# Mask rows from PSUM, fillers, later dots and a matmul fold in a clustered-attention chain

## What was changed

- Head 0 and head 1 get their mask rows by copies from the transposed mask in PSUM (ScalarE those of q, VectorE those of k). The separate transposes of head 0 and the DMAs of head 1 go.
- Fillers (products into an unused place) stand ahead of and behind the transposes of the first mask.
- The second half of the dots of unit 1 comes behind step 0 instead of ahead of it; the transposes of its mask come behind step 2; GpSimd weighs its hits.
- ScalarE takes a square root ahead of the first wait, which loads the table.
- The fold is a matmul with two stacked 64x64 identities, which adds the halves; VectorE multiplies by the reciprocal denominators as it stores, and GpSimd's scaling goes. The blocks folded by GpSimd come behind heads 5, 6, 9, 10, 13 and 14 instead of 5, 7, 9, 11, 13 and 14.

```diff
+        def turned_rows(j, tp):
+            at = tp * 4 * C + j * 2 * C
+            return ps[at:at + C, 7, 0:HALF].rearrange("p (a c) -> p a c", a=R)
...
-                for i in (2 * j, 2 * j + 1):
-                    own = x[:, b, :, BLOCKS[i] * D:(BLOCKS[i] + 1) * D]
-                    by_row = rden[:, 2 * i + b, :, :].rearrange("p a r -> p (a r)")
-                    nc.gpsimd.tensor_tensor(own, own, by_row.unsqueeze(2).broadcast_to([P, NT, D]),
-                                            ALU.mult).then_inc(x_scaled, 1)
...
+                    pool.wait_ge(hit_done, 2)
+                    nc.gpsimd.tensor_tensor(hit_w[:, :, :], hit[:, :, :],
+                                            first_src.unsqueeze(1).broadcast_to([P, 4 * NT, C]),
+                                            ALU.mult).then_inc(hit_w_done, 1)
...
+            act.wait_ge(cen_cleared, 1)
+            nc.scalar.activation(cen_n[:, 4:5], cen_b[:, 0, 0:1], ACT.Sqrt)
...
+            def place_q_rows(n):
+                act.wait_ge(mask_turned, n + 1)
+                for tp in range(2):
+                    nc.scalar.activation(mask_place(q2[n], tp), turned_rows(0, tp), ACT.Copy,
+                                         scale=float(BIG ** 0.5)).then_inc(q_rows_placed, 1)
+
+            place_q_rows(0)
             store_mask(0)
             exponent(0, 0, 0)
-            for t in range(2):
+            for t in range(3):
                 step(0, 0, t)
+            place_q_rows(1)
+            step(0, 0, 3)
             store_mask(1)
-            act.wait_ge(mask_stored, 2)
-            for tp in range(2):
-                nc.scalar.dma_start(as_f32(mask_place(k2[1], tp)),
-                                    as_f32(rows_of(1, 1, tp))).then_inc(k2_masked[1], 16)
-            for t in range(2, 4):
-                step(0, 0, t)
...
             def store_x(n, s, a, i):
+                dve.wait_ge(rden_done, 2 * n + a + 1)
                 dve.wait_ge(fold_ready, AHEAD + 2 * n + a + 1)
                 at = BLOCKS[i] * D
-                nc.vector.tensor_reduce(x[:, s, R * a:R * a + R, at:at + D],
-                                        ps[:, o_bank(n, a), 0:HALF].rearrange("p (r e d) -> p r d e", r=R, e=2),
-                                        axis=AX.X, op=ALU.add).then_inc(x_stored, 1)
+                nc.vector.tensor_tensor(x[:, s, R * a:R * a + R, at:at + D],
+                                        ps[:, o_bank(n, a), 0:R * D].rearrange("p (r d) -> p r d", r=R),
+                                        rden[:, a, :].unsqueeze(2).broadcast_to([P, R, D]),
+                                        ALU.mult).then_inc(x_stored, 1)
...
+            place_k_rows(0)
             for t in range(2):
                 minimum(0, 0, t)
+            step(0, 0, 0)
             largest_dot(1)
             hits(1)
-            step(0, 0, 0)
-            weigh_hits(1)
+            step(0, 0, 1)
             first_hit(1)
             masks(1)
-            for t in range(1, 4):
-                step(0, 0, t)
+            step(0, 0, 2)
+            place_k_rows(1)
+            step(0, 0, 3)
...
                 pe.wait_ge(o_stored, 2 * n + a + 1)
                 for r in range(R):
-                    last = nc.tensor.transpose(ps[:, o_bank(n, a), r * P:(r + 1) * P], o_s[:, r * P:(r + 1) * P],
-                                               ident)
+                    last = nc.tensor.matmul(ps[:, o_bank(n, a), r * D:(r + 1) * D], o_s[:, r * P:(r + 1) * P], fold,
+                                            start=True, stop=True)
                 last.then_inc(fold_ready, 1)
...
-            for j in range(2):
-                turn_rows(j)
+            keep_busy(4)
             turn_mask(0)
+            keep_busy(3)
             scores(0, 0, 0)
             scores(0, 0, 1)
             dots(1, 0)
+            step(0, 0, 0)
             dots(1, 1)
-            step(0, 0, 0)
             step(0, 0, 1)
+            step(0, 0, 2)
             turn_mask(1)
-            step(0, 0, 2)
             step(0, 0, 3)
```

More of the change, by code:

```diff
@@ L50 @@
 ROW_LAG = 2
-FOLD_AT = (5, 7, 9, 11, 13, 14)
 RAW_OUT = 4
@@ L67, in sb @@
             return stack.enter_context(nc.sbuf_tensor(name, [P] + shape, dt))
-        cst = sb(main, "cst", [P + C])
+        cst = sb(main, "cst", [P + D + C])
         ident = cst[:, 0:P]
-        first_src = cst[:, P:P + C]
+        fold = cst[:, P:P + D]
+        first_src = cst[:, P + D:P + D + C]
         ln = sb(main, "ln", [B * NT, 11])
@@ L121, in build @@
         den = sb(att, "den", [2, R])
-        rden = sb(att, "rden", [NH, 2, R])
+        rden = sb(att, "rden", [2, R])
         dot_max = sb(att, "dot_max", [4 * NT])
@@ L197, in build @@
         low_ready = sem("low_ready")
-        x_stored, x_scaled = sem("x_stored"), sem("x_scaled")
+        x_stored = sem("x_stored")
         mask_ready = sem("mask_ready")
@@ L207, in build @@
         q2_first, k1_first, k2_first = sem("q2_first"), sem("k1_first"), sem("k2_first")
-        rows_turned = sem("rows_turned")
         q_rows_placed, k_rows_placed = sem("q_rows_placed"), sem("k_rows_placed")
@@ L407, in serve @@
                     load_dots(2)
[L408 to L411, removed]
-                    for tp in range(2):
-                        if n > 1 or j == 0:
+                else:
+                    sp.wait_ge(mask_stored, unit_of(n) + 1)
+                    for j, (t, done) in enumerate(((q2[s], q2_masked[s]), (k2[s], k2_masked[s]))):
+                        for tp in range(2):
                             sp.dma_start(as_f32(mask_place(t, tp)), as_f32(rows_of(n, j, tp))).then_inc(done, 16)
-                if loads and n > 1:
+                if loads:
                     sp.wait_ge(k_split, n + 1)
@@ L542, in fold_block @@
                 block = quad[:, :, 0:wide]
-                pool.wait_ge(rden_done, 2 * (step + 2) + 2)
                 pool.wait_ge(x_stored, AHEAD + 2 * (step + 2) + 2)
-                for i in (2 * j, 2 * j + 1):
-                    own = x[:, b, :, BLOCKS[i] * D:(BLOCKS[i] + 1) * D]
-                    by_row = rden[:, 2 * i + b, :, :].rearrange("p a r -> p (a r)")
-                    nc.gpsimd.tensor_tensor(own, own, by_row.unsqueeze(2).broadcast_to([P, NT, D]),
-                                            ALU.mult).then_inc(x_scaled, 1)
-                pool.wait_ge(x_scaled, 2 * fold_order(b, j) + 2)
                 nc.gpsimd.tensor_tensor(total, near, far, ALU.add).then_inc(both_done, 1)
@@ L605, in _ @@
                 if n == 1:
+                    pool.wait_ge(hit_done, 2)
+                    nc.gpsimd.tensor_tensor(hit_w[:, :, :], hit[:, :, :],
+                                            first_src.unsqueeze(1).broadcast_to([P, 4 * NT, C]),
+                                            ALU.mult).then_inc(hit_w_done, 1)
                     split_w1(0)
[L607 to L611, removed]
+                if n >= 5 and (n - 5) % 4 < 2:
+                    fold_block((n - 5) % 4, (n - 5) // 4)
+                    if n in (9, 10):
+                        fold_edges(n - 9)
                 if n < NH - 1:
@@ L674, in store_mask @@
                 act.wait_ge(mask_turned, u + 1)
+                if u < 2:
+                    act.wait_ge(k_rows_placed, 2 * u + 2)
                 if u >= 4:
-                    for s in range(2):
-                        act.wait_ge(q2_masked[s], 32 * (u - 3))
-                        act.wait_ge(k2_masked[s], 32 * (u - 3))
+                    for masked in (q2_masked[u % 2], k2_masked[u % 2]):
+                        act.wait_ge(masked, 32 * (u // 2 * 2 - 3))
                 nc.scalar.activation(mask_r[u % 4][:, :, :].rearrange("p a b -> p (a b)"), ps[:, 7, 0:HALF],
@@ L983, in invert @@
                 dve.wait_ge(den_done, 2 * n + a + 1)
-                nc.vector.reciprocal(rden[:, n, a, :], den[:, a, :]).then_inc(rden_done, 1)
+                nc.vector.reciprocal(rden[:, a, :], den[:, a, :]).then_inc(rden_done, 1)
             def store_x(n, s, a, i):
+                dve.wait_ge(rden_done, 2 * n + a + 1)
                 dve.wait_ge(fold_ready, AHEAD + 2 * n + a + 1)
                 at = BLOCKS[i] * D
-                nc.vector.tensor_reduce(x[:, s, R * a:R * a + R, at:at + D],
-                                        ps[:, o_bank(n, a), 0:HALF].rearrange("p (r e d) -> p r d e", r=R, e=2),
-                                        axis=AX.X, op=ALU.add).then_inc(x_stored, 1)
+                nc.vector.tensor_tensor(x[:, s, R * a:R * a + R, at:at + D],
+                                        ps[:, o_bank(n, a), 0:R * D].rearrange("p (r d) -> p r d", r=R),
+                                        rden[:, a, :].unsqueeze(2).broadcast_to([P, R, D]),
+                                        ALU.mult).then_inc(x_stored, 1)
             def step(n, s, t, more=True):
@@ L1060, in _, with place_k_rows @@
             first_masks(1)
-            dve.wait_ge(rows_turned, 2)
```

(30 more changed lines are left out.)

## What the kernel has to compute

```python
# B, H, S, D = 2, 8, 768, 64; 16 clusters; DM = 512
q_assign = argmax(einsum('bhsd,hcd->bhsc', q_n, c_n))      # k_assign alike
mask = q_assign[:, :, :, None] == k_assign[:, :, None, :]
scores = where(mask, scale * q @ k.T, -1e9)
attn = exp(scores - max(scores)); attn = attn / (sum(attn) + 1e-9)
x = (attn @ v) laid out as (B, S, DM)
u = x + real(fft(fft(x, axis=1), axis=2))
y = u + relu(layernorm(u) @ w_ch1) @ w_ch2
h = relu(y @ w_in); out = (h * sigmoid(conv3(h))) @ w_out
```

## Where the time went without the edit

| | before |
|---|---|
| median of 3 runs | 724.9 us (722.6 to 725.52) |
| profiled execution, its own time | 722.99 us |
| its span | 721.2 us |
| mean granted TensorE clock | 0.986 |
| busy TensorE / VectorE / ScalarE / GpSimd | 704.2 / 381.1 / 305.5 / 267.2 us |
| chain that ended last | TensorE 88%, ScalarE 5%, VectorE 5% |

### Profiler output for the unedited kernel

The page is one execution under the profiler, slowest core; times in us unless marked ns, Lnnn a source line. Parts: engine busy times, 40 slices in busy tenths (PEclk is TensorE's granted clock), DMA queues, the critical chain, the costliest instruction groups (busy, mean ns, idle before and its releaser), DMA issues.

```text
span 721.2 us, 10167 instructions
## 1 busy us (share of the span) xinstructions
PE 704.2 (98%) x3803; PEld 614.5 (85%) x3803; DVE 381.1 (53%) x708; ACT 305.5 (42%) x624; POOL 267.2 (37%) x295
## 2 busy tenths in 40 slices
PE   8899999999999999999999999999999999999998
PEld 7798888989888889988888888888888899988876
DVE  4688889788888883972312311122111289934410
ACT  4477677776768773211002010021100277733410
POOL 6376687685959707077820000000032060000000
PEclk7799999999999999999999999999999999999999
DMA  5335435242445202033300000001040350000011
GB/s 172 89 92 142 118 88 145 61 105 69 119 129 147 66 2 67 30 88 107 113 15 1 1 0 1 1 4 55 0 146 30 85 148 1 1 30 30 25 44 50
DMA packets 26177, 47.17 MB, mean 65 GB/s; under 512 B 3792, under 2 KB 11024, under 8 KB 25872
## 3 DMA queue, kind: packets, MB, share of 16 engines
q1 hardware_dynamic: 23520, 38.13, 18.7%
q0 software_dynamic: 2336, 7.95, 3.5%
q10 hardware_dynamic: 272, 0.44, 0.2%
HBM read 35.98 MB, written 3.15 MB: 54 GB/s over the span
## 4 chain that ended last, share of the span: by engine, by line
PE 88%; ACT 5%; DVE 5%; issue 1%; ACTq 0%; DMA 0%; DVEq 0%
PE ps L1567 18%; PE ps L1533 18%; PE ps L1329 10%; PE ps L1315 9%; PE ps L1615 9%; PE ps L1629 9%; PE ps L1304 4%; PE ps L1305 4%; PE ps L1259 3%; ACT prob L689 2%; PE ps L1410 1%; ACT pt_h L700 1%; PE ps L1465 1%; PE ps L1339 1%; DVE xt_l L1199 0%
## 5 line engine op out<-in xcount | busy, mean ns | idle before, releaser
L1147 DVE SCALAR_TENSOR_TENSOR hid_l<-ps,hid_h 128x512 fp32r<-128x512 f32 x48 | 33.2, 691 | 197.3 <-ACT hid_h L797 197.3
L910 DVE TENSOR_TENSOR pt_l<-ps,pt_h 128x384 fp32r<-128x384 f32 x192 | 105.5, 549 | 41.8 <-ACT pt_h L700 41.6
L797 ACT ACTIVATE hid_h<-ps 128x512 fp32r<-128x512 f32 x48 | 28.7, 598 | 223.7 <-PE ps L1533 223.7
L700 ACT ACTIVATE pt_h<-ps 128x384 fp32r<-128x384 f32 x192 | 94.5, 493 | 59.2 <-PE ps L1315 58.9
L1315 PE MATMUL ps<-cst,prob 128*128 128x128 f32 x576 | 98.5, 282 | 6.5 <-ACT prob L689 3.5
L1315 PEld LDWEIGHTS ps<-cst,prob 128*128 128x128 f32 x576 | 70.8, 145 | 26.4 <-issue 11.6
L903 DVE TENSOR_REDUCE row_min<-ps 128x1 f32<-128x768 f32 x96 | 90.9, 947 | 2.7 <-PE ps L1305 2.7
L689 ACT ACTIVATE prob<-ps,row_min 128x768 f32<-128x768 f32 x96 | 86.4, 900 | 2.4 <-DVE row_min L903 2.4
L1567 PE MATMUL ps<-w_h,hid_h 128*128 128x512 f32 x192 | 76.2, 397 | 0.0
L1567 PE MATMUL ps<-w_h,hid_l 128*128 128x512 f32 x192 | 75.5, 393 | 0.0
L1304 PE MATMUL ps<-k,q 80*128 80x384 f32 x192 | 74.7, 389 | 0.3 <-DVE k L1062 0.3
(11 more groups left out here) (176 smaller groups left out, 1535.6 us busy)
## 6 DMA issues: line engine op xcount, KB each, us to landing
w_raw<-in_moe_w_ch SPq DMA_DIRECT2D x24, 256.0 KB, 2.6
raw_d<-in_q SPq DMA_DIRECT2D x8, 384.0 KB, 3.5
raw_v<-in_v SPq DMA_DIRECT2D x16, 192.0 KB, 2.5
out<-out_s SPq DMA_DIRECT2D x12, 256.0 KB, 2.0
raw_qk<-in_k SPq DMA_DIRECT2D x15, 192.0 KB, 3.2
raw_qk<-in_q SPq DMA_DIRECT2D x15, 192.0 KB, 3.2
q<-q SPq DMA_DIRECT2D x15, 192.0 KB, 3.6
k<-k SPq DMA_DIRECT2D x15, 192.0 KB, 4.3
```

The source lines that it names most:

```text
L700: nc.scalar.activation(pt_h[a][:, R * hf:R * hf + R, (t % R) * P:(t % R + 1) * P], ps[:, 4 + hf, 0:HALF].rearrange("p (j c) -> p j c", j=R ...
L910: nc.vector.tensor_tensor(pt_l[a][part], ps[:, 4 + hf, 0:HALF].rearrange("p (j c) -> p j c", j=R), as_f32(pt_h[a][part]), ALU.subtract).th ...
```

## Forecast, written ahead of the run

The prediction took TensorE to bound the attention part. It summed 724.9 + 6 (folding) - 6.3 (start) = 724.6 us, no change, and predicted 724.5 us, range 717 to 731.5 us.

## On the chip

Change in run time: -0.67%.

| | before | after |
|---|---|---|
| median of 8 runs each | 723.66 us (722.37 to 725.52) | 719.15 us (716.81 to 720.2) |
| ratio | | 0.9933, 95% interval 0.9914 to 0.9952 |
| profiled execution, its span | 722.99 us, 721.2 us | 716.81 us, 715.0 us |
| mean granted clock in the profile | 0.986 | 0.993 |
| busy TensorE / VectorE / ScalarE / GpSimd | 704.2 / 381.1 / 305.5 / 267.2 us | 702.2 / 376.0 / 306.5 / 254.7 us |

The change makes the kernel faster, by 4.5 us or 0.67%. One execution of an experiment (the new folding alone) ran at a mean granted clock of 0.651 and took 984 us; it was the profiled one, so only the other times of that kernel are used.

What follows compares the result with a forecast made beforehand.

Steps and rivals of the forecast that it cites:

- +6 us for the new folding: Attention part: 32 folds as products add 9.9 us on TensorE, part vanishing in its waits, so +6 us.
- -6.3 us for the new start: Way to heads 0 and 1: idle stretches, clock dip, fillers and early table load together give back 6.3 us.
- The price of a product on TensorE: Each fold in attention: six records of 0.107 us at 64 columns, 0.64 us instead of 0.33 us.
- How much of it would be hidden: Of the folds' 9.9 us, part vanishes where TensorE waits for the exponent and its copies; 6 us remain.
- the store is off the path: VectorE's store of each fold reads half as much, but is off the path; no gain was counted.
- GpSimd's scaling was off the path: In the folding, GpSimd loses the scaling, which is off the path; no gain was counted.
- two idle stretches: TensorE at the start: 1.18 us before the second mask's transposes and 1.88 us before a probabilities transpose go, about 3.1 us.
- a dip of the clock: After the second idle stretch the granted clock is 0.58; without the idle this should go, about 1 us.
- 2 us for fillers: At the start, fillers may bring 2.4 GHz back sooner but can hold back mask and scores; net 2 us gained.
- early table load: At the start, loading the table ahead gains at most 0.3 us, since fillers hold TensorE to 5.35 us anyway.
- a record of a filler at 0.43 us at the low clock: Fillers at the start: each record costs 0.43 us at the low clock and can hold back mask and scores.

## Afterwards

### Why the prediction held in its range, though its main terms missed

The forecast was no change, 724.5 us in a range of 717 to 731.5 us; measured were 719.15 us, 0.67% faster (0.48% to 0.86%). The forecast added +6 us for the new folding and -6.3 us for the new start. Measured, the folding gave about -2.2 us and the start about -2.2 us. The first term was 8 us too high and the second 4 us too low, so half of the first error was made up for by the second. That the number lies inside the range is partly luck. The sum also stood on 724.9 us, the median of three executions, where eight gave 723.66 us.

**The main cause of the gain is twofold, in about equal shares: the new folding and the new start.** The folding alone, put into the kernel before, gave 720.96 us against 723.12 us, which is 0.29% (0.15% to 0.43%). The new start with the old folding gave 721.86 us against 724.25 us, which is 0.31% (0.07% to 0.55%). Together that is the measured 0.67% within the intervals. The folding gains because VectorE's store got 0.2 us shorter and TensorE waits for that store at most folds: 4.4 us less, against 2.5 us more for the products.

**The price of a product on TensorE was right.** The prediction took a fold from 0.33 to 0.64 us, by records of 0.104 us at 32 and 0.213 us at 128 columns. The timeline after shows 0.62 us. (The 0.213 us was a price of the low clock, as the fillers below show; it did no harm because the estimate leaned on the other record.) 32 folds make 9.3 us of TensorE's work.

**How much of it would be hidden was under-rated.** The prediction let 6 us of it through. Measured from first to last fold, products instead of transposes cost 2.3 us with the long store and 2.5 us with the short one. They cost where dots follow the fold (six intervals between folds went from 8.25 to 8.59 us) and at the last fold (3.66 to 3.98 us). Everywhere else TensorE had waited about 0.4 us for ScalarE's exponent behind the fold, 8.6 us in 23 waits of the weight load, and the longer fold fell into that wait. These waits are there in both kernels with transposes and in neither kernel with products, whatever the store. The share of busy time did not show them: TensorE was 98% busy before and is 98% busy after. The busy share counts modelled ends of matmuls that overlap in the pipeline. In the stretch from 43 to 275 us the weight load was busy 203.43 us before and 216.59 us after. The Trainium skill says in "Perfetto Trace Analysis", section "Identifying the Most-Contended Engine", that matmul busy time is no good measure of headroom, and that the busy share of weight loads is a better one. Here the trace agrees, 88% before and 93% after (of 232 us) where matmuls showed 98% and 99%.

**The step that failed most was "the store is off the path".** VectorE seemed idle enough, 53% of the span. But the folds of all heads (save the last one's second) and TensorE's products with the values share one PSUM bank, so the next of these products waits until VectorE's store has emptied it. In the traces that product begins 0.14 to 0.17 us behind the end of the store at 24 of 31 folds, with the long store and with the short one. The store got 0.196 us shorter (544 to 348 ns); 24 times that is 4.7 us. Measured between first and last fold, with nothing exchanged but the store and the scaling, were 4.4 us with products (240.54 to 236.11 us) and 4.65 us with transposes (238.25 to 233.60 us). The weight load's waits ahead of the values, 3.8 us in 21, went with the store's length in the same way: 4.0 us with products and the long store, none with transposes and the short store. In a head without dots the period fell from 14.42 us (225.17 to 239.59) to 14.07 us (218.88 to 232.95) although TensorE had 0.6 us more to do; two stores save 0.39 us. The reason for the shorter store is that it reads 192 columns instead of 384: a product or difference of the same kind over 384 columns (VectorE's low part) takes 547 ns, as the old store did. The Trainium skill gives VectorE's time from PSUM in "VectorE: DVE Perf Modes", section "The TRN2 errata", as 120 cycles and one for each element, at 0.96 GHz; an estimate by it is 525 ns for 384 columns and 325 ns for 192. The trace agrees within 25 ns, and its durations are what counts here.

**GpSimd's scaling was off the path, as predicted.** The products cost 2.5 us where neither kernel of the pair had the scaling, and 2.3 us where only the one with transposes had it, so the scaling is worth 0.2 us at most.

**At the start the sum was too high, -6.3 us against -2.2 us.** Its terms were 3.1 us for two idle stretches, 1 us for a dip of the clock, 2 us for fillers and at most 0.3 us for an early table load. The idle stretches did go, but 2.28 us of other idle came in their place in the profile after: 0.43 us for an exponent, 0.60 us for the second mask, and 1.25 us for a low part on VectorE, which now copies mask rows (1.14 us for two) just ahead of it. In two other traces behind the new start, those of the old folding and of the long store, 1.56 and 1.25 us of such idle are left. The dip of the clock came again in the profile after (0.51 from 29 to 32 us) and not in those two. Putting only head 1's work back moved the first fold from 41.11 to 42.79 us in traces with the same first scores, while the times (719.84 against 719.15 us, in different series) do not separate the two. So this share of 1.7 us is read from traces only. The rest of the new start, that is head 0's copies, the fillers and the early table, is worth about 1 us by the times: 719.84 us with the rest and the new folding, against 720.96 us with the new folding alone, and the intervals of the two just touch.

**The fillers gave nothing that can be measured, where 2 us were expected.** Without them the kernel took 719.42 us, with them 719.15 us. When the clock comes back differs from execution to execution: behind the same start and the same fillers it was at 1.00 over 18 to 24 us in two traces and at 0.50 in two others. In the trace without fillers the products of the scores became short again at about 24 us, sooner than in the two with 0.50 (28 and 30 us). Their price was wrong as well: the prediction put a record of a filler at 0.43 us at the low clock, and in the profile after, with the granted clock at 0.50, six of them take 1.49 us and begin every 0.21 us (12.36, 12.57, 12.79, 13.00 us):

```profile
12.36 1.49 PE L1380 MATMUL ps<-cen_b 128*128 128x128 f32 x6
```

The differing clock also is why the profile of the changed kernel, first fold at 37.62 us, flatters the start: the old folding behind the same start had it at 40.56 us, the long store at 41.11 us. The two fastest of the eight runs took 716.8 and 716.9 us, the other six 718.6 to 720.2 us. The Trainium skill says in "TensorE: Matmul & The Clock Gate", section "What's actually happening", that the chip's window runs free of the kernel's start, and that the moment of the change varies by 500 ns either way for it. The traces agree that the moment varies, but here by far more, and that decides: the clock came back at about 15 us in one and at about 30 us in another.

**What stays open.** The part behind the last fold took 440.4 to 441.3 us in the traces with products and 439.95 to 440.4 us in those with transposes. One fold there waits for nothing else, which explains 0.3 us; the rest was not looked into. Which part of the new start brings how much is not settled by the times. Nor was the early load of the table tried alone; the dots begin 0.25 us sooner (6.17 instead of 6.42 us), and fillers still hold TensorE to 5.3 us.

### What to carry to other kernels

In a loop through several engines a busy share of 98% on one of them is not proof that it is the limit: look for stretched instructions and for waits of the weight load, and price work on the other engines of the loop by the loop's period. Ask of every short operation which engine waits for the buffer that it empties, and how soon behind its end that engine goes on: that is how 0.2 us of a store became 4.4 us. Moving an addition from VectorE into a matmul paid 4.4 us and cost 2.5 us, though in plain work it saved 6.3 us and cost 9.3 us. The chain of waits of one kernel shows where the path runs, not what a change was worth; here it left ScalarE by the part of the change that cost time. Before crediting a change at the start of a kernel from one trace, compare several with the same code up to there: in four such traces the first fold came at 36.05 and 37.62 us, with the clock back by 16 us, and at 40.56 and 41.11 us, with the clock low past 27 us.

### What the runs showed of the hardware

- Behind the same start the low clock lasted until about 15 us in one execution and beyond 27 us in others, with TensorE busy nearly all that time. In one kernel (the old folding behind the new start) a mean granted clock of 0.995 came with 717.18 us and those of 0.985 with about 722 us, but two executions at 1.000 took 719.61 and 723.43 us, so the mean does not tell the time.
- The granted clock in the profile can miss a low stretch. In the trace without fillers it reads 1.00 all along, while products of the scores last 0.52 us each there until 23 us, as at 0.50 elsewhere, and 0.34 us later. These are the windows and the timeline of TensorE without fillers:

```profile
18.00:21.00 3.00, 3.00 (x14) 3.00 (x14) 1.90 (x2) 0.99 (x2) 0.35 (x1) 1.00 0.65 131
```

```profile
18.70 0.52 PE L1305 MATMUL ps<-k,q 128*128 128x384 f32 x1
19.02 2.60 PE L1264 MATMUL ps<-cen_b,raw_d 128*128 128x32 f32 x12
...
24.03 1.52 PE L1264 MATMUL ps<-cen_b,raw_d 128*128 128x32 f32 x12
...
25.93 0.34 PE L1305 MATMUL ps<-k,q 128*128 128x384 f32 x1
```

The twelve records of the dots take 2.60 us and then 1.52 us: the clock did change between them.

- A float32 product of 128 columns (a filler) took 0.213 us a record both at the very start, where the profile reads 1.00, and where it reads 0.50. So the reading of 1.00 at the start is doubtful as well.
